# Transposes and scores in turns on TensorE, in the attention part of an attention and mixture-of-experts kernel

## The chip, the core and the metric

One Trainium2 chip, one of its cores. The metric is the device time of one execution in microseconds (us). Times of a single instruction are in nanoseconds (ns) where marked. The engines are TensorE (PE, with its weight loads shown apart as PEld), VectorE (DVE), ScalarE (ACT), GpSimd (POOL) and SyncE (SP, which issues DMA transfers). Each engine runs its own program in order and waits on semaphores for the others.

## The reference

```python
def _attn_ref(q, k, v):                       # 2 x 8 heads, seq 1152, head_dim 64
    q_pool = q.reshape(B, H, S // 2, 2, D).mean(axis=3)
    scores = scale * np.matmul(q_pool, k.transpose(0, 1, 3, 2))
    scores = scores - np.max(scores, axis=-1, keepdims=True)
    attn = np.exp(scores)
    attn = attn / (np.sum(attn, axis=-1, keepdims=True) + 1e-09)
    return np.matmul(attn, v)

def reference(...):
    x = attention output as (1152 tokens, 512)
    x = _moe_ref(x, ...)     # 8 experts, each token to one of them, with capacity
    return _moe2_ref(x, ...) # 8 experts, all tokens through all, gates balanced 8 times
```

Only the attention part is touched by the change. There are 16 heads, each with 576 pooled queries, 1152 keys and a head dimension of 64.

## The kernel before

The program has three sections: attention over 16 heads, the first mixture of experts, the second. In attention the 576 queries of a head are cut into five tiles of 128 rows (the last has 64 that count), and the 1152 keys into three chunks of 384 columns. Work proceeds in slots, one for each tile t = 0 to 4 of a head g, and every engine runs its own list for a slot:

- PE: three times three transposes of 128x128 (`turn_probs`, L1036) turn the probabilities of tile t, one chunk c after another, into PSUM. Then come the scores of the tile two slots ahead (`scores`, L1026): for each chunk two matmuls of 384 columns. Then `misc` (in slot 3 `turn_out`, L1066, for the head before) and `beside`, pieces of the product with the values (`values`, L1051).
- ACT: for each chunk a copy of the transposed probabilities out of PSUM (`p_hi`, L517), and behind the three copies the exponential of the next tile over all 1152 columns (`exps`, L524). In slots 0 and 2 `evac_ot` (L540) stands ahead of the copies.
- DVE: for each chunk a subtraction that makes the low part of the copied probabilities (`p_lo`, L727), and right behind it the move of a chunk of scores out of PSUM with its running minimum (`move_scores`, L718). In slot 3 `finish` follows.
- POOL splits keys, queries and values of the next head into high and low parts.

The order of the work is that of the code; there is no scheduler. The waits that tie the engines are these. A chunk of transposes of tile t waits for the exponential of tile t (`exp_done`) and for the low part of the chunk three earlier (`pl_done`), since three PSUM banks are used in turn. The copy waits for its chunk of transposes (`pt_ready`), the low part for the copy (`ph_done`). A chunk of scores waits until the chunk four earlier has been moved (`s_moved`), since four banks are used in turn. The exponential waits for the moves of its tile. In ACT's program:

```python
                    for c in range(NC):
                        p_hi(g, v, t, c)
                    if not (last and t == QT - 1):
                        exps(*ahead(g, v, t, 1))
```

The heads are run by `over_heads`: heads 0 and 1 written out, heads 2 to 13 in a loop with four heads in a pass, heads 14 and 15 written out.

Of the kernel before, what the change touches and what calls it, by code (L numbers as in the profile page):

```python
# [13 lines left out]
def build_attention_moe_moe(nc, q, k, v, moe_w_gate, moe_w1, moe_w2, moe2_w_gate, moe2_w1, moe2_w2, out, CAP):  # L14
# [17 lines left out]
    NC = S // CH  # L32
# [24 lines left out]
    with ctx:  # L57
# [175 lines left out]
        def ahead(g, v, t, n):  # L233
            return (g, v, t + n) if t + n < QT else (g + 1, (v + 1) % 4, t + n - QT)
# [45 lines left out]
        def is_last(g):  # L280
            return isinstance(g, int) and g == G - 1
# [727 lines left out]
        def _(pe):  # L1009
            mm = nc.tensor.matmul  # L1010

            def scores(g, v, t, c):
                u = v % 2
                if t == 0 and c == 0:
                    pe.wait_ge(qs_done, g + 1)
                    if not is_first(g):
                        pe.wait_ge(ks_done, 2 * g)
                if t == 0 and is_first(g):
                    pe.wait_ge(k0_done, c + 1)
                if t == 2 and c == 0:  # L1020
                    if not (isinstance(g, int) and g < 2):
                        pe.wait_ge(misc_free, g - 1)
                elif not (is_first(g) and t == 0):
                    pe.wait_ge(s_moved, SCH * g + NC * t + c - (2 if t == 1 else 3))
                for i in (0, 1):
                    last = mm(psum[:, s_bank(t, c), 0:CH], qs[u][i][:, t * P:(t + 1) * P],  # L1026
                              ksp[u][:, c * CH:(c + 1) * CH], start=(i == 0), stop=(i == 1))
                last.then_inc(s_ready, 1)

            def turn_probs(g, v, t, c):  # L1030
                m = chunk(v, t, c)
                pe.wait_ge(exp_done, QT * g + t + 1)
                if not (is_first(g) and m < TBANKS):
                    pe.wait_ge(pl_done, SCH * g + NC * t + c - TBANKS + 1)
                for j in range(JC):
                    last = nc.tensor.transpose(psum[:, BPT + m % TBANKS, j * P:(j + 1) * P],  # L1036
                                               prob[buf(v, t)][:, (c * JC + j) * P:(c * JC + j + 1) * P], ident[:, :])
                last.then_inc(pt_ready, 1)
# [37 lines left out]
            def beside(g, v, t, part):  # L1076
                if BESIDE[t][part] is None:
                    return
                if t >= 2:
                    values(g, v, 0, *BESIDE[t][part])  # L1080
                elif not is_first(g):
                    values(g - 1, (v - 1) % 4, 1, *BESIDE[t][part])

            def misc(g, v, t):
                if t == TURN and is_last(g):
                    pe.wait_ge(s_moved, SCH * G - NC)
                    prefix(0)
                if t == TURN and not is_first(g):
                    turn_out(g - 1)
# [14 lines left out]
            def head(g, v):  # L1104
                last = is_last(g)
                for t in range(QT):
                    nxt = not (last and t >= QT - 2)
                    for c in range(NC):
                        turn_probs(g, v, t, c)
                    for c in range(NC):  # L1110
                        if nxt:
                            scores(*ahead(g, v, t, 2), c)
                    misc(g, v, t)
                    beside(g, v, t, 0)
                    beside(g, v, t, 1)

            pe.wait_ge(consts, 16)
            for t in (0, 1):
                for c in range(NC):
                    scores(0, 0, t, c)  # L1120
            over_heads(pe, head)
            LV = (G - 1) % 4
            values(G - 1, LV, 1, 0, VSTEPS)
# [210 lines left out]
```

## Time and profile before

| | before |
|---|---|
| median of 3 runs | 1380.02 us (1377.36 to 1382.0) |
| the profiled execution, its time | 1380.57 us |
| the profiled execution, its span | 1378.8 us |
| first transposes of attention / those of slot 0 of head 15 | 22.32 us / 278.77 us from the span's start |
| PE busy over the span | 1312.7 us (95%) |

The profile is one execution. A span is the time from the first to the last instruction. A row of a timeline gives the start of a run of like instructions, how long it lasts, its engine, the line of code, the operation, what it writes and reads and how many there are. In brackets stand the engine's idle time ahead of it and what ended it. Runs of matmuls overlap at their edges, since one begins before the last has drained.

### The profile page before, as it was taken

To read this page: it belongs to the slowest core of one execution; us is meant where nothing else is said; L and a number is where in the kernel's file an instruction comes from. 1 tells how busy PE (TensorE), PEld (TensorE's weight loads), DVE (VectorE), ACT (ScalarE), POOL (GpSimd) and SP (SyncE) were. 2 spreads that over 40 slices of the span, in tenths; PEclk is the share of its full clock that TensorE was granted. 3 is DMA by queue.
4 is the path that set the end of the run, shared out by engine and by line. 5 is a ranking of instruction groups with operands and counts; after the bars stand their busy time and mean duration, and the time that the engine had idled before them with its cause. 6 is when DMAs were issued, how large, how long until landed. Compare 5 with 4: busy or idle time off the path is not lost.

```text
span 1378.8 us, 22483 instructions
## 1 busy us (share of the span) xinstructions
PE 1312.7 (95%) x7812; PEld 1227.3 (89%) x7812; DVE 518.6 (38%) x1321; ACT 502.2 (36%) x1029; POOL 490.0 (36%) x406
## 2 busy tenths in 40 slices
PE   4999999966999999799999999999999999999999
PEld 3998989966999999689899999999999999999998
DVE  4998989971222222414512222221112111211221
ACT  3777777763455545211311312312212212213111
POOL 5465555429577767401401402302202202203200
PEclk9999999987999999799999999999999999999999
DMA  6733333127556664400200300200201101100001
GB/s 147 216 96 87 86 87 86 57 96 249 185 163 205 209 203 152 135 0 1 92 32 0 122 0 26 96 0 30 91 0 59 62 0 61 61 0 0 0 0 68
DMA packets 61080, 112.44 MB, mean 82 GB/s; under 512 B 5727, under 2 KB 15523, under 8 KB 61032
## 3 DMA queue, kind: packets, MB, share of 16 engines
q1 hardware_dynamic: 52936, 94.92, 23.0%
q10 hardware_dynamic: 6624, 12.39, 2.9%
q0 software_dynamic: 1472, 4.54, 1.0%
q8 instruction: 23, 0.38, 0.1%
q14 instruction: 25, 0.20, 0.0%
HBM read 97.86 MB, written 14.16 MB: 81 GB/s over the span
## 4 chain that ended last, share of the span: by engine, by line
PE 89%; ACT 3%; DVE 3%; issue 2%; DMA 2%; POOL 0%; SPq 0%; DVEq 0%; ACTq 0%; POOLq 0%
PE psum L1168 36%; PE psum L1181 29%; PE psum L1200 7%; PE psum L1036 5%; PE psum L1026 4%; PE psum L1051 4%; PE psum L1066 1%; ACT acts L517 1%; ACT small L524 1%; ACT raw L524 1%; PE psum L1213 1%; PE psum L1158 1%; DMA raw<-in_k_dram 1%; PE psum L1131 0%; DVE acts L727 0%
## 5 line engine op out<-in xcount | busy, mean ns | idle before, releaser
L1168 PE MATMUL psum<-acts,wsplit 128*128 128x384 f32 (+1 forms) x3072 | 518.9, 328 | 2.5 <-issue 1.5
L1168 PEld LDWEIGHTS psum<-acts,wsplit 128*128 128x128 f32 x3072 | 508.8, 190 | 5.1 <-issue 2.0
L1181 PE MATMUL psum<-wsplit,acts 128*128 128x512 f32 x1728 | 397.6, 390 | 0.0
L1181 PEld LDWEIGHTS psum<-wsplit,acts 128*128 128x128 f32 x1728 | 323.9, 188 | 66.1
L447 POOL TENSOR_TENSOR wsplit<-raw,wsplit 128x512 fp32r<-128x512 f32 x128 | 162.5, 1297 | 497.7 <-ACT wsplit L517 497.7
L621 ACT ACTIVATE acts<-psum 128x384 fp32r<-128x384 f32 (+1 forms) x256 | 120.7, 471 | 574.5 <-PE psum L1168 573.9
L866 DVE SCALAR_TENSOR_TENSOR acts<-psum,acts 128x384 fp32r<-128x384 f32 (+1 forms) x256 | 136.2, 532 | 376.9 <-ACT acts L621 376.6
L452 POOL TENSOR_TENSOR wsplit<-raw,wsplit 128x512 fp32r<-128x512 f32 x128 | 161.0, 1296 | 135.0 <-ACT wsplit L517 135.0
L517 ACT ACTIVATE wsplit<-raw 128x512 fp32r<-128x512 f32 (+1 forms) x259 | 155.5, 623 | 89.2 <-PE psum L1181 75.2
L998 DVE SCALAR_TENSOR_TENSOR x<-psum,pr,x 128x512 f32<-128x512 f32 x63 | 47.3, 752 | 293.5 <-PE psum L1181 293.5
L517 ACT ACTIVATE acts<-psum 128x384 fp32r<-128x384 f32 (+2 forms) x282 | 116.2, 457 | 82.6 <-PE psum L1036 50.6
L727 DVE TENSOR_TENSOR acts<-psum,acts 128x384 fp32r<-128x384 f32 (+1 forms) x240 | 122.4, 511 | 17.3 <-ACT acts L517 10.2
L1026 PE MATMUL psum<-wsplit,acts 128*128 128x384 f32 x480 | 106.9, 359 | 17.4 <-DVE acts L827 12.1
L1200 PE MATMUL psum<-acts,wsplit 128*128 128x288 f32 x768 | 114.1, 300 | 0.0
L1200 PEld LDWEIGHTS psum<-acts,wsplit 128*128 128x128 f32 x768 | 103.1, 188 | 0.0
L1026 PEld LDWEIGHTS psum<-wsplit,acts 128*128 128x128 f32 x480 | 82.4, 194 | 18.2 <-POOL ebase L404 12.0
L1051 PE MATMUL psum<-acts,wsplit 128*128 128x256 f32 (+1 forms) x576 | 90.4, 297 | 0.9 <-DVE acts L727 0.9
L1051 PEld LDWEIGHTS psum<-acts,wsplit 128*128 128x128 f32 x576 | 83.3, 188 | 1.1 <-DVE acts L727 1.1
L371 POOL TENSOR_TENSOR small<-small 128x576 f32<-128x576 f32 x16 | 22.6, 1410 | 111.9 <-PE psum L1026 91.8
L1036 PE MATMUL psum<-ident,raw 128*128 128x128 f32 x360 | 48.6, 276 | 6.7 <-DVE acts L727 3.8
L1036 PE MATMUL psum<-ident,small 128*128 128x128 f32 x360 | 49.0, 279 | 4.5 <-ACT small L524 2.7
L524 ACT ACTIVATE small<-small,low 128x1152 f32<-128x1152 f32 x40 | 50.5, 1262 | 3.0 <-DVE small L718 3.0
(119 smaller groups left out, 721.4 us busy)
## 6 DMA issues: line engine op xcount, KB each, us to landing
raw<-in_moe_w_dram SPq DMA_DIRECT2D x64, 1024.0 KB, 5.1
raw<-in_k_dram SPq DMA_DIRECT2D x32, 288.0 KB, 5.7
small<-in_q_dram SPq DMA_DIRECT2D x30, 288.0 KB, 4.3
small<-in_v_dram SPq DMA_DIRECT2D x16, 288.0 KB, 5.6
slots_in<-zero SPq DMA_DIRECT2D x1, 4608.0 KB
small<-slots_in ACTq DMA_DIRECT2D x8, 576.0 KB, 4.7
slots_out<-small ACTq DMA_DIRECT2D x7, 576.0 KB, 6.9
out_dram<-x ACTq DMA_DIRECT2D x9, 256.0 KB, 2.5
```

Source lines behind the costliest of these rows:

```text
L447: pool.tensor_tensor(w1s[1][:, :, fs], raw1[hf][:, :, rsl], w1s[0][:, :, fs].bitcast(F32), ALU.subtract).then_inc(lo_done, 1)
L452: pool.tensor_tensor(w2s[1][:, f, :], raw2[f // (FC // 2)][:, f % (FC // 2), :], w2s[0][:, f, :].bitcast(F32), ALU.subtract).then_inc(lo_d ...
L517: nc.scalar.activation(out, in_, ACT.Copy).then_inc(s, 1)
L621: nc.scalar.activation(hs[0][:, f, 0:w], psum[:, f % HBANKS, 0:w], ACT.Relu).then_inc(h_hi, 1)
L727: nc.vector.tensor_tensor(pts[r][1][:, js, col:col + qw(t)], psum[:, BPT + m % TBANKS, 0:CH].rearrange("p (j n) -> p j n", j=JC)[:, :, 0:q ...
L866: nc.vector.scalar_tensor_tensor(hs[1][:, f, 0:w], psum[:, f % HBANKS, 0:w], 0.0, hs[0][:, f, 0:w].bitcast(F32), ALU.max, ALU.subtract).th ...
L1026: last = mm(psum[:, s_bank(t, c), 0:CH], qs[u][i][:, t * P:(t + 1) * P], ksp[u][:, c * CH:(c + 1) * CH], start=(i == 0), stop=(i == 1))
L1036: last = nc.tensor.transpose(psum[:, BPT + m % TBANKS, j * P:(j + 1) * P], prob[buf(v, t)][:, (c * JC + j) * P:(c * JC + j + 1) * P], iden ...
L1051: last = mm(psum[:, BPV, 0:GW[r]], vsp[v % 2][:, j, :], pts[r][i][:, j, :], start=(n == 0), stop=(n == VSTEPS - 1))
L1168: last = mm(psum[:, f % HBANKS, 0:w], w1s[a][:, c, f * P:(f + 1) * P], src[z][:, c, cols], start=(i == 0), stop=(i == 3 * DC - 1))
L1181: last = mm(psum[:, bank, :], hs[a][:, f, t0:t0 + P], w2s[z][:, f, :], start=(i == 0), stop=(i == 3 * FC - 1))
L1200: last = mm(psum[:, BY + c % 2, 0:CAP], w2s[a][:, f, c * P:(c + 1) * P], hs[z][:, f, 0:CAP], start=(i == 0), stop=(i == 3 * FC - 1))
```

## The change

In the loop over a slot on PE, the separate loop over the chunks of scores is merged into the one over the chunks of transposes. PE now makes the three transposes of chunk 0, the scores of chunk 0, the three transposes of chunk 1, and so on. What follows in the slot, and the programs of all other engines, are as before.

```diff
                     for c in range(NC):
                         turn_probs(g, v, t, c)
-                    for c in range(NC):
                         if nxt:
                             scores(*ahead(g, v, t, 2), c)
                     misc(g, v, t)
```

The order on PE in slot 1 of head 0 before the change is shown first. `ident,small` and `ident,raw` are transposes of probabilities (the buffers of the tiles lie in small and raw), `wsplit,acts` are scores. The waits of an instruction stand in brackets.

```order
L1036 MATMUL psum<-ident,small 128x128 [waits pl_done,exp_done]
L1036 MATMUL psum<-ident,small 128x128 x2
L1036 MATMUL psum<-ident,small 128x128 [waits pl_done,exp_done]
L1036 MATMUL psum<-ident,small 128x128 x2
L1036 MATMUL psum<-ident,small 128x128 [waits pl_done,exp_done]
L1036 MATMUL psum<-ident,small 128x128 x2
L1026 MATMUL psum<-wsplit,acts 128x384 [waits s_moved]
L1026 MATMUL psum<-wsplit,acts 128x384
L1026 MATMUL psum<-wsplit,acts 128x384 [waits s_moved]
L1026 MATMUL psum<-wsplit,acts 128x384
L1026 MATMUL psum<-wsplit,acts 128x384 [waits s_moved]
L1026 MATMUL psum<-wsplit,acts 128x384
```

The same slot on PE after the change:

```order
L1036 MATMUL psum<-ident,small 128x128 [waits pl_done,exp_done]
L1036 MATMUL psum<-ident,small 128x128 x2
L1026 MATMUL psum<-wsplit,acts 128x384 [waits s_moved]
L1026 MATMUL psum<-wsplit,acts 128x384
L1036 MATMUL psum<-ident,small 128x128 [waits pl_done,exp_done]
L1036 MATMUL psum<-ident,small 128x128 x2
L1026 MATMUL psum<-wsplit,acts 128x384 [waits s_moved]
L1026 MATMUL psum<-wsplit,acts 128x384
L1036 MATMUL psum<-ident,small 128x128 [waits pl_done,exp_done]
L1036 MATMUL psum<-ident,small 128x128 x2
L1026 MATMUL psum<-wsplit,acts 128x384 [waits s_moved]
L1026 MATMUL psum<-wsplit,acts 128x384
```

The transposes of chunk 1 now stand behind one chunk of scores, those of chunk 2 behind two; the scores of chunk 0 stand ahead of six transposes that they followed. The same instructions with the same waits are there, and the lists of ACT, DVE, POOL and SP are unchanged.

## Rows read from the trace of the kernel before

**Rows 1.** The page: PE's busy time, and its granted clock in 40 slices.

```profile
PE 1312.7 (95%) x7812; PEld 1227.3 (89%) x7812; DVE 518.6 (38%) x1321; ACT 502.2 (36%) x1029; POOL 490.0 (36%) x406
...
PEclk9999999987999999799999999999999999999999
```

**Rows 2.** Busy time by stretch: stretch, length, PE, PEld, DVE, ACT, POOL, clock, DMA.

```profile
168.00:222.00 54.00, 51.23 (x374) 49.30 (x373) 48.11 (x153) 40.09 (x84) 28.67 (x22) 1.00 0.35 86
...
228.60:245.27 16.67, 16.38 (x123) 16.09 (x122) 15.47 (x52) 12.82 (x27) 9.22 (x9) 1.00 0.37 89
```

**Rows 3.** Timeline of PE, head 12.

```profile
228.60 1.15 PE L1036 MATMUL psum<-ident,small 128*128 128x128 f32 x9
229.50 1.30 PE L1026 MATMUL psum<-wsplit,acts 128*128 128x384 f32 x6
230.65 1.33 PE L1051 MATMUL psum<-acts,wsplit 128*128 128x320 f32 x8
231.82 1.16 PE L1036 MATMUL psum<-ident,small 128*128 128x128 f32 x9
...
235.33 1.15 PE L1036 MATMUL psum<-ident,raw 128*128 128x128 f32 x9
...
238.39 1.20 PE L1036 MATMUL psum<-ident,raw 128*128 128x128 f32 x9 [0.29 <-ACT raw L524]
...
242.39 1.15 PE L1036 MATMUL psum<-ident,small 128*128 128x128 f32 x9
...
245.27 0.93 PE L1036 MATMUL psum<-ident,small 128*128 128x128 f32 x7
```

**Rows 4.** Timeline of ACT, slots 2, 3 and 4 of the same head.

```profile
235.86 1.25 ACT L517 ACTIVATE acts<-psum 128x384 fp32r<-128x384 f32 x3
236.98 1.27 ACT L524 ACTIVATE raw<-raw,low 128x1152 f32<-128x1152 f32 x1
...
238.98 1.26 ACT L517 ACTIVATE acts<-psum 128x384 fp32r<-128x384 f32 x3 [0.64 <-PE psum L1036]
...
242.92 0.98 ACT L517 ACTIVATE acts<-psum 128x192 fp32r<-128x192 f32 x3 [1.46 <-PE psum L1036]
...
243.80 1.25 ACT L524 ACTIVATE small<-small,low 128x1152 f32<-128x1152 f32 x1
```

**Rows 5.** Timeline of DVE, slot 2 of the same head.

```profile
237.34 0.55 DVE L727 TENSOR_TENSOR acts<-psum,acts 128x384 fp32r<-128x384 f32 x1
...
238.34 0.55 DVE L727 TENSOR_TENSOR acts<-psum,acts 128x384 fp32r<-128x384 f32 x1
```

**Rows 6.** Timeline, start of head 6 (slot 0 begins at 123.85).

```profile
127.50 0.56 DVE L727 TENSOR_TENSOR acts<-psum,acts 128x384 fp32r<-128x384 f32 x1 [2.51 <-issue]
...
130.20 0.55 PE L1036 MATMUL psum<-ident,raw 128*128 128x128 f32 x3 [0.52 <-DVE acts L727]
...
130.78 0.49 ACT L517 ACTIVATE acts<-psum 128x384 fp32r<-128x384 f32 x1 [0.58 <-PE psum L1036]
```

**Rows 7.** Timeline of PE: slots of heads 0, 1 and 15.

```profile
22.32 2.18 PE L1036 MATMUL psum<-ident,small 128*128 128x128 f32 x9 [0.37 <-ACT small L524]
...
26.32 0.88 PE L1036 MATMUL psum<-ident,small 128*128 128x128 f32 x6
...
39.08 1.15 PE L1036 MATMUL psum<-ident,small 128*128 128x128 f32 x9
...
278.77 1.15 PE L1036 MATMUL psum<-ident,raw 128*128 128x128 f32 x9
...
290.12 1.37 PE L1036 MATMUL psum<-ident,raw 128*128 128x128 f32 x9 [0.16 <-ACT raw L524]
```

**Rows 8.** What PE waited for in the run: total us, times, longest.

```profile
PE psum L1036 <- DVE acts L727: 5.4, 11, 0.8
...
PE psum L1036 <- ACT raw L524: 2.9, 9, 0.8
PE psum L1036 <- ACT small L524: 2.7, 9, 0.4
```

## The prediction

> **What bounds the kernel now.** The page first: TensorE (PE) is busy for 95% of the span and its granted clock is full nearly throughout [rows 1]. The edit touches only the attention section, so the stretch 168 to 222 us comes next: PE is busy there for 51.2 of 54 us, VectorE (DVE) for 48.1, ScalarE (ACT) for 40.1 [rows 2]. All three are near their limit, so neither a busy share nor the name of the busiest engine decides; what matters is which chain of waits closes each slot. For that I read the timeline of PE through one undisturbed head, 228.60 to 245.27 us [rows 3]. Write T for the transposes of a tile (L1036), S for the scores of the tile two slots ahead (L1026), V for the value product (L1051). The starts of T cut the head into slots 0 to 4 of 3.22, 3.51, 3.06, 4.00 and 2.88 us, together 16.67 us.
>
> Most slots are closed by PE's own work: T starts as V's last matmul drains. Slot 2 is not. PE sits idle for 0.29 us before the T at 238.39, until ACT's L524. L524 is the exponential of the tile that T reads, and it stands in ACT's program behind the three copies (L517) of the previous tile's transposes. So there is a loop through the slot: T, copies, exponential, next T. In slot 2 it reads [rows 4]: T starts at 235.33; the first copy starts at 235.86 (+0.53); the three copies take until the exponential starts at 236.98 (+1.12, 0.37 each); the next T starts at 238.39 (+1.41). Sum 3.06 us, exactly slot 2. The other slots have little slack against 3.06: 0.16, 0.45, 0.94; slot 4 has shorter copies, (243.80 - 242.92)/3 = 0.29 each [rows 4], so its loop is 0.53 + 0.88 + 1.41 = 2.82 against 2.88. A lengthening of this loop is therefore nearly all paid.
>
> DVE also works in the order T's copy, then a chunk of scores; a pair of both takes 1.00 us (237.34 to 238.34) [rows 5], three pairs 3.0 us, below every slot but 4, where its first operation is shorter.
>
> **The change, part by part.** It adds, removes and lengthens no instruction. PE has the same 9 transposes and 6 score matmuls in a slot; nothing changes on ACT, DVE, POOL or SP, and no DMA moves.
>
> *What moves later.* Chunk 0 of T stays first. Chunk 2 of T now has two chunks of S in front of it. From rows 3, 9 transposes take 229.50 - 228.60 = 0.90 us from start to start, so a chunk of T is 0.30; 6 score matmuls take 230.65 - 229.50 = 1.15, so a chunk of S is 0.38. Chunk 2 of T therefore starts at 2 x (0.30 + 0.38) = 1.36 us into the slot, before it was 0.60. From a chunk's start to its copy's start it is 0.53 [rows 4], so the last copy can start at 1.89; before, ACT itself was the limit and it started at 0.53 + 2 x 0.37 = 1.27. The new loop is 1.36 + 0.53 + 0.37 + 1.41 = 3.67 us.
>
> *A little more.* Where T had to wait, its first copy comes later: 238.39 to 238.98 is 0.59, not 0.53 [rows 3, 4], and with a chunk alone 130.20 to 130.78 is 0.58 [rows 6]. Nearly every T will now start out of a wait, also in slots that used to run on without a gap. I add 0.07 for it: 3.74, and with the rounding of the single rows I use 3.75 us. In slot 4 the last copy takes 0.29: 1.36 + 0.53 + 0.29 + 1.41 = 3.59, without the 0.07, since T(4) follows a slot that PE fills.
>
> *The new head.* Slots 0, 1 and 2 become 3.75 each (PE's own work there, 3.2, 3.5 and 2.8, is hidden in the loop, and the difference is new idle time ahead of T). Slot 3 keeps 4.00, because turn_out (L1066) and V fill it. Slot 4 becomes 3.59. Sum 11.25 + 4.00 + 3.59 = 18.84 us, against 16.67: 2.17 more for a clean head.
>
> *What is given back.* Scores come earlier, for chunk 0 by 0.60 us. The work behind them is DVE's, and DVE is no longer late. With p the start of a slot, its first copy-subtraction can start at about 1.05, the first move then follows, and pair c is ready at most at 2.05, 3.05, 4.05; the next slot asks for it at 3.75 + 1.05. The transposes of the next slot need the first of them by 3.75 and the last by 3.75 + 1.36, so DVE closes no slot. This absorbs what DVE costs today. At 127.50 DVE starts after 2.51 us of idle time that ends on nothing in the profile ("issue"); PE waits for it at 130.20 [rows 6], and the head is 2.5 us longer; it happens twice, at the start of two passes of the loop over heads. DVE will reach that point some 0.3 us before the next T instead of 1.1 us behind it, and the slack of its later pairs hides the rest. So I take all 14 heads from 39.08 to 278.77 us [rows 7] at 18.84: 263.8, against 239.69 now: **+24.1**.
>
> *The ends.* Head 0 runs from 22.32 to 39.08 [rows 7]. Its slots 1 to 4 (12.76 us) become 3 x 3.75 + 3.59 = 14.84: +2.1. Its slot 0 starts at the lower level of the clock (nine transposes take 2.18 us there, 1.15 later), so the loop's growth of 0.61 counts about twice: +1.2. Head 15 has S in three slots only. They take 290.12 - 278.77 = 11.35 us now, since a routing step on DVE delays one; three loops are 11.25: 0. Behind it nothing but the start time moves. Sum: 24.1 + 2.1 + 1.2 = **+27.4 us**.
>
> The profiled execution took 1380.57 us, 0.5 above the median of 1380.02. I forecast 1380.0 + 27.4, about **1407.5 us**.
>
> **What alternating could cost PE itself.** Two more switches from S to T and two more from T to S stand in each slot. T to S at 228.60/229.50 and V to T at 231.82 (V's drain ends at 230.65 + 1.33 = 231.98) start before the previous matmul has drained [rows 3], so I take a switch at nothing. The trace has no S directly followed by a T that did not wait; the upper bound is that each waits for the drain of S: 229.50 + 1.30 - 230.65 = 0.15 us, 0.30 in a slot.
>
> The Trainium skill speaks on both sides here. "TensorE: Matmul & The Clock Gate", Part 2, says that weight loads are pulled ahead of matmuls in flight; by that the switch is free. The same page, Part 3 ("The mechanism", on what overlaps), says that a load overlaps only with matmuls of another row group; by that every switch drains. The V-to-T row goes with the first, and no row here has S to T.
>
> **Rivals.**
> - *Each S-to-T switch drains* (the second rule). Price 0.30 us in 75 slots: +22, so about 1430. For it: no row of this very switch. Against it: V to T, the same kind of switch, overlaps. Chance 0.10.
> - *Faster: DVE's waits were the price, and they go.* PE waits ahead of T for DVE 5.4 us and for ACT 2.9 + 2.7 us in the run [rows 8]. If moving scores forward removed all of it, the time would be 1380 - 11 = 1369. It decides at the slack of the loop: the last copy may come at most some 0.16 us later in slot 0 and not at all in slot 2. I find 0.6 later. Chance 0.03.
> - *No change*, 1380: the exponential would have to be released by something that does not sit behind the third copy, so that T's later chunks matter to nobody. The 3.06 us of slot 2 speak against it, since the chain adds up to the slot. Chance 0.05.
> - *The clock drops.* New gaps of up to 1 us ahead of T could take PE to half its clock; the 16.4 us of PE work in each of 14 heads [rows 2] would double, to 1600 us. But PE stays busy for some 16.4 of 18.8 us [rows 2], and a gap of 0.52 us [rows 6] falls in a stretch that rows 1 show at full clock. Chance 0.02.
> - *The loop as worked out*, 1398 to 1416: 0.80.
>
> **The numbers.** The likeliest case by itself spans 1398 to 1416: 0.1 us in 75 slots is 7.5 us, either way. The whole range reaches up towards the draining switches and leaves out the rest: 1396 to 1424. A measurement of this kernel tells 0.3% (4 us) from no change. Slower by more: 0.80 + 0.10 + 0.02 = 0.92; same 0.05; faster 0.03.
>
> **What would show it.** In the profile after: a T to S to T pattern with clean heads of 18.8 us and slots 0 to 2 all near 3.75; PE idle ahead of T, ended by L524 and not by L727, in four of five slots; ACT waiting for L1036 between its copies, 0.68 us apart; the exponential starting 2.3 us into a slot, before 1.65; DVE busy for some 82% of a head (15.47 us of 18.84). Wrong if slots stay at 3.2 and 3.5 (ACT's third copy then was not waited for), if pairs of T and S take more than 0.68 us (a switch costs), or if T waits for L727 (DVE closes the loop).

## The result and the profile after

| | before | after |
|---|---|---|
| median | 1379.54 us (1377.36 to 1382.0, 4 runs) | 1404.45 us (1403.63 to 1405.54, 4 runs) |
| the profiled execution: time, span | 1380.57, 1378.8 us | 1404.2, 1402.4 us |

The ratio is 1.0181, with a 95% interval of 1.0162 to 1.02. The change makes the kernel 24.9 us slower; 27.4 were forecast, and 1404.45 lies inside the range.

PE's busy time and the granted clock of the changed kernel, from the page (compare [rows 1]):

```profile
PE 1317.1 (94%) x7812; PEld 1219.5 (87%) x7812; DVE 513.4 (37%) x1321; ACT 515.5 (37%) x1029; POOL 489.9 (35%) x406
...
PEclk9999999996999999899999999999999999999999
```

The clock is as full as it was. The timeline of PE through one head of the changed kernel (start, length, engine, line; x3 is a chunk of transposes, x2 one of scores):

```profile
247.37 0.55 PE L1036 MATMUL psum<-ident,small 128*128 128x128 f32 x3 [0.48 <-ACT small L524]
247.68 0.59 PE L1026 MATMUL psum<-wsplit,acts 128*128 128x384 f32 x2
248.11 0.49 PE L1036 MATMUL psum<-ident,small 128*128 128x128 f32 x3
248.35 0.60 PE L1026 MATMUL psum<-wsplit,acts 128*128 128x384 f32 x2
248.79 0.49 PE L1036 MATMUL psum<-ident,small 128*128 128x128 f32 x3
249.03 0.60 PE L1026 MATMUL psum<-wsplit,acts 128*128 128x384 f32 x2
249.47 1.33 PE L1051 MATMUL psum<-acts,wsplit 128*128 128x320 f32 x8
251.09 0.55 PE L1036 MATMUL psum<-ident,small 128*128 128x128 f32 x3 [0.29 <-ACT small L524]
...
254.81 0.55 PE L1036 MATMUL psum<-ident,raw 128*128 128x128 f32 x3
...
258.53 0.55 PE L1036 MATMUL psum<-ident,raw 128*128 128x128 f32 x3 [0.87 <-ACT raw L524]
...
262.47 0.49 PE L1036 MATMUL psum<-ident,small 128*128 128x128 f32 x3
...
265.97 0.55 PE L1036 MATMUL psum<-ident,small 128*128 128x128 f32 x3 [0.48 <-ACT small L524]
```

Slots 0 to 4 now read 3.72, 3.72, 3.72, 3.94 and 3.50 us, together 18.60, where [rows 3] gave 3.22, 3.51, 3.06, 4.00 and 2.88, together 16.67. Three quite different amounts of PE work now end in the same 3.72 us: the mark of a loop of waits that is longer than all of them. The loop can be read from ACT's timeline in slot 0 of the same head:

```profile
247.96 0.49 ACT L517 ACTIVATE acts<-psum 128x384 fp32r<-128x384 f32 x1 [0.36 <-PE psum L1036]
248.63 0.49 ACT L517 ACTIVATE acts<-psum 128x384 fp32r<-128x384 f32 x1 [0.19 <-PE psum L1036]
249.31 0.49 ACT L517 ACTIVATE acts<-psum 128x384 fp32r<-128x384 f32 x1 [0.19 <-PE psum L1036]
249.70 1.25 ACT L524 ACTIVATE small<-small,low 128x1152 f32<-128x1152 f32 x1
250.85 0.19 ACT L524 ACTIVATION_READ_ACCUMULATOR small<-small,low 128x1 f32 x1
```

ACT stands idle for 0.19 us ahead of the second and of the third copy, each time for PE's transposes. The third chunk starts at 248.79 (+1.42), its copy at 249.31 (+0.52), the exponential at 249.70 (+0.39), the next transposes at 251.09 (+1.39): 3.72.

What PE waited for in the whole run (compare [rows 8]):

```profile
PE psum L1036 <- ACT small L524: 14.9, 25, 1.5
PE psum L1036 <- ACT raw L524: 14.7, 24, 1.5
...
PE psum L1036 <- DVE acts L727: 0.4, 1, 0.4
```

The waits for the exponential went from 5.6 to 29.6 us, by 24.0. The waits for DVE's low parts fell from 5.4 to 0.4, so the two together grew by 19.0. The rest of the loss stands in PE's busy time, which went from 1312.7 to 1317.1 us though its instructions are the same: the two make 23.4 of the 23.6 us by which the spans differ. The loop shows in both. When a T starts out of a wait, the last matmul of V ahead of it drains with nothing beside it; when T follows at once, the two overlap (231.98 - 231.82 = 0.16 us in [rows 3]). The T at 254.81 shows no idle time at all, since V ends there (253.19 + 1.63), and yet it starts 1.39 us behind its exponential (253.42), like the others.

### The profile page after: what moved, and what is told of

Read it like the earlier page. It is cut to its first block, busy times and chain, and to the rows that moved or that the text cites. A ratio compares the mean times of both kernels' runs of the same rounds, so it can differ in the third digit from the quotient of the medians.

```text
span 1402.4 us, 22483 instructions
## 1 busy us (share of the span) xinstructions
PE 1317.1 (94%) x7812; PEld 1219.5 (87%) x7812; DVE 513.4 (37%) x1321; ACT 515.5 (37%) x1029; POOL 489.9 (35%) x406
## 4 chain that ended last, share of the span: by engine, by line
PE 88%; ACT 5%; issue 3%; DVE 2%; DMA 2%; POOL 0%; ACTq 0%; SPq 0%; DVEq 0%; POOLq 0%
PE psum L1167 36%; PE psum L1180 28%; PE psum L1199 7%; PE psum L1036 7%; PE psum L1026 5%; PE psum L1051 3%; ACT small L524 2%; ACT raw L524 2%; PE psum L1066 1%; PE psum L1212 1%; PE psum L1157 1%; ACT acts L517 1%; DMA small<-in_q_dram 1%; DMA wgr<-in_moe_w_gate_dram 0%; PE psum L1138 0%
## 5 line engine op out<-in xcount | busy, mean ns | idle before, releaser
L1180 PEld LDWEIGHTS psum<-wsplit,acts 128*128 128x128 f32 x1728 | 323.7, 188 | 66.3
L517 ACT ACTIVATE acts<-psum 128x384 fp32r<-128x384 f32 (+2 forms) x282 | 128.7, 457 | 108.7 <-PE psum L1036 75.0
L1026 PE MATMUL psum<-wsplit,acts 128*128 128x384 f32 x480 | 144.9, 385 | 17.5 <-POOL ebase L404 13.3
L727 DVE TENSOR_TENSOR acts<-psum,acts 128x384 fp32r<-128x384 f32 (+1 forms) x240 | 122.5, 512 | 53.0 <-ACT acts L517 52.7
L1026 PEld LDWEIGHTS psum<-wsplit,acts 128*128 128x128 f32 x480 | 74.3, 195 | 18.4 <-POOL ebase L404 13.3
L1036 PE MATMUL psum<-ident,small 128*128 128x128 f32 x360 | 61.3, 280 | 14.9 <-ACT small L524 14.9
L1036 PE MATMUL psum<-ident,raw 128*128 128x128 f32 x360 | 60.0, 277 | 15.1 <-ACT raw L524 14.7
L1036 PEld LDWEIGHTS psum<-ident,small 128*128 128x128 f32 x360 | 44.0, 141 | 26.0 <-ACT small L524 22.9
```

Source lines behind the costliest of these rows:

```text
L517: nc.scalar.activation(out, in_, ACT.Copy).then_inc(s, 1)
L727: nc.vector.tensor_tensor(pts[r][1][:, js, col:col + qw(t)], psum[:, BPT + m % TBANKS, 0:CH].rearrange("p (j n) -> p j n", j=JC)[:, :, 0:q ...
L1180: last = mm(psum[:, bank, :], hs[a][:, f, t0:t0 + P], w2s[z][:, f, :], start=(i == 0), stop=(i == 3 * FC - 1))
```

## The experiments

T0 stands for the transposes of chunk 0, S0 for the scores of chunk 0, and so on. Each edit is one or both of two: the order of the calls in PE's slot, and the place of the exponential in ACT's. Only e7 does something else and shortens the exponential. Each is set against the kernel before, measured in the same comparison.

| run | PE's slot | exponential stands | median, us | ratio to before (95%) |
|---|---|---|---|---|
| after | T0 S0 T1 S1 T2 S2 | behind copy 3 | 1404.45 | 1.0181 (1.0162 to 1.02) |
| e1 | T0 T1 S0 T2 S1 S2 | behind copy 3 | 1386.76 | 1.0045 (1.0031 to 1.0058) |
| e2 | T0 S0 T1 T2 S1 S2 | behind copy 3 | 1387.17 | 1.0058 (1.0044 to 1.0071) |
| e4 | S0 T0 T1 T2 S1 S2 | behind copy 3 | 1376.92 | 0.9978 (0.9968 to 0.9988) |
| e7 | as after, 768 columns in the exponential | behind copy 3 | 1387.93 | 1.0042 (1.0028 to 1.0056) |
| e3 | as after | ahead of copy 3 | 1375.28 | 0.9963 (0.995 to 0.9976) |
| e10 | as e3, once more | ahead of copy 3 | 1375.59 | 0.9969 (0.9959 to 0.998) |
| e8 | as after | ahead of copy 2 | 1419.57 | 1.0276 (1.026 to 1.0292) |
| e5 | as before | ahead of copy 3 | 1382.36 | 1.0005 (0.9996 to 1.0014) |
| e6 | as e4 | ahead of copy 3 | 1377.81 | 0.9977 (0.9967 to 0.9988) |
| e9 | as e1 | ahead of copy 3 | 1373.25 | 0.9955 (0.9943 to 0.9967) |

### e1 and e2: only one chunk of scores ahead of the third chunk

```diff
-                    for c in range(NC):
-                        turn_probs(g, v, t, c)
-                        if nxt:
-                            scores(*ahead(g, v, t, 2), c)
+                    for k, c in (("T", 0), ("T", 1), ("S", 0), ("T", 2), ("S", 1), ("S", 2)):
+                        if k == "T":
+                            turn_probs(g, v, t, c)
+                        elif nxt:
+                            scores(*ahead(g, v, t, 2), c)
```

For e2 the list is T0, S0, T1, T2, S1, S2.

> The order in a slot is T0 T1 S0 T2 S1 S2: only one chunk of scores stands ahead of the third chunk of transposes. Theory (the loop through the third copy and the exponential): the third chunk starts 1.04 us into the slot, the loop is 1.04 + 0.53 + 0.38 + 1.40 = 3.35 us; slots of about 3.35, 3.5, 3.35, 3.95 and 3.2 us, a head of 17.3 against 18.6 with full turns; total about 1384 (1380 to 1388). Rival (each additional switch between scores and transposes costs PE time): one of the two additional switches of the full turns is left, so half of the 24.5 us: 1392.

> The order in a slot is T0 S0 T1 T2 S1 S2. The third chunk stands where it stands in the run with T0 T1 S0 T2, so the loop theory expects the same time as that run within 2 us, about 1384, although the second chunk is now late too. If what counts is the second chunk (ACT idle between copies 0 and 1), this one is slower than the other by some us, up to 1392.

Both came out as the loop theory has it: 1386.8 and 1387.2, the bounds of the two overlap, and 5 us below what half of the loss would be. PE's timeline in e1, slots 0 and 1:

```profile
250.73 0.88 PE L1036 MATMUL psum<-ident,small 128*128 128x128 f32 x6
...
251.79 0.49 PE L1036 MATMUL psum<-ident,small 128*128 128x128 f32 x3
...
254.10 0.87 PE L1036 MATMUL psum<-ident,raw 128*128 128x128 f32 x6
```

The third chunk starts 1.06 us into the slot, and the slot is 3.37 long where full turns gave 1.42 and 3.72: 0.36 less and 0.35 less. It is the place of the third chunk that counts. Where the second stands makes little: a clean head takes 17.44 us in e2 and 17.31 in e1, and the medians differ by 0.4.

### e3 and e10: full turns, the exponential ahead of the third copy

```diff
                     for c in range(NC):
+                        if c == 2 and not (last and t == QT - 1):
+                            exps(*ahead(g, v, t, 1))
                         p_hi(g, v, t, c)
-                    if not (last and t == QT - 1):
-                        exps(*ahead(g, v, t, 1))
```

> Full turns as in the changed kernel on PE, but ACT makes the exponential of the next tile ahead of the third copy. Loop theory: the exponential now hangs on the second chunk, which starts at 0.68: 0.68 + 0.53 + 0.38 + 1.40 = 3.0 us, below PE's own work in most slots; PE sets the pace again with 16.4 to 16.7 us a head, and the late starts of DVE are hidden: total 1370 to 1378, faster than both kernels. Rival (switches cost, or the alternation itself): nothing changes on PE, so 1400 to 1405.

PE makes the same instructions in the same order as in the changed kernel, and the 24.9 us are gone, with 5 more. PE and ACT in slot 2 of a head of e3:

```profile
247.51 0.49 PE L1036 MATMUL psum<-ident,raw 128*128 128x128 f32 x3
...
249.10 1.25 ACT L524 ACTIVATE small<-small,low 128x1152 f32<-128x1152 f32 x1
...
250.50 0.55 PE L1036 MATMUL psum<-ident,small 128*128 128x128 f32 x3 [0.20 <-ACT small L524]
```

The exponential starts 1.59 us into the slot, the next transposes at 2.99, as worked out. This settles the case against the switches: they are all still there, and a slot that PE's own work fills is no longer than before the change (slot 1 of that head 3.50 us, 3.51 in [rows 3]). One part of the expectation failed: DVE's pause at the start of two passes is not hidden here. Heads 6 and 10 take 18.1 and 18.0 us beside 16.51 for a clean one, since slots that short have no slack to hide it in.

### e7: a shorter exponential

```diff
-                nc.scalar.activation(prob[b], prob[b], ACT.Exp, ...
+                nc.scalar.activation(prob[b][:, 0:2 * CH], prob[b][:, 0:2 * CH], ACT.Exp, ...
```

> Full turns as in the changed kernel, with ACT's order as it was, but the exponential covers only 768 of the 1152 columns: the exponential of the last 384 keys is left out. That takes 0.38 us out of the loop (the slope between a copy of 384 columns, 0.49, and the exponential of 1152, 1.25). Loop theory: slots 0 and 2 of 3.72 become 3.34, slot 1 becomes 3.55 (PE's own work), slot 4 3.12, a head 17.3 instead of 18.6 us; total about 1385 (1382 to 1389). Rival (PE's switches or DVE set the new slots): an ACT operation off the path gets shorter and the total stays at 1402 to 1405.

1387.9 us. The exponential takes 0.93 instead of 1.25 us, and the slot follows:

```profile
252.20 0.55 PE L1036 MATMUL psum<-ident,small 128*128 128x128 f32 x3 [0.16 <-ACT small L524]
...
254.53 0.93 ACT L524 ACTIVATE raw<-raw,low 128x768 f32<-128x768 f32 x1
...
255.60 0.55 PE L1036 MATMUL psum<-ident,raw 128*128 128x128 f32 x3
```

This is slot 0 of a head: 255.60 - 252.20 = 3.40 against 3.72, 0.32 less, the same 0.32 that the exponential lost (I had put it at 0.38). From its start to the next transposes it is 254.53 to 255.60, 1.07 us, where it was 1.39. Slot 2 falls by more, to 3.34, since its T now starts without a wait, which gives back the 0.06 of a late start. Slot 1 is filled by PE's own work (3.56). The exponential of an engine that is busy for three quarters of the section (54.5 of 74 us in the changed kernel, from 210 to 284) sets the slot.

### e8: the exponential earlier still

The edit is that of e3 with `c == 1`.

> Full turns, the exponential ahead of the second copy. The loop through T shrinks to 2.3 us, but now two copies, two low parts and two moves of DVE stand behind each exponential, and the last move releases the next one: 1.35 + 0.52 + 1.0 + 1.0 + 0.06 = 3.9 us. Theory: DVE's chain closes the slot, about 3.9 us each, a head of 19.5, total 1415 to 1425. Rival (the earlier the exponential the better): 1375 or less.

1419.6, slower than anything else, as worked out. There is a second loop, and it now closes four of the five slots: ACT's exponential waits for the last move of DVE, which waits for copies that stand behind the exponential before. ACT's timeline in e8:

```profile
240.61 1.26 ACT L524 ACTIVATE small<-small,low 128x1152 f32<-128x1152 f32 x1 [0.85 <-DVE small L718]
...
244.56 1.26 ACT L524 ACTIVATE small<-small,low 128x1152 f32<-128x1152 f32 x1 [1.46 <-DVE small L718]
```

244.56 - 240.61 is 3.95 us from one exponential to the next; 3.9 was expected. The five intervals of this head are 3.89, 3.97, 3.32, 3.95 and 3.89, together 19.02 (19.5 expected); the 3.32 lies behind the half-wide tile, where DVE's subtractions are shorter.

### e4: one chunk of scores ahead of the transposes

> The order in a slot is S0 T0 T1 T2 S1 S2: one chunk of scores moves ahead of the transposes, into the idle time in which PE waits for the exponential. Transposes stay together, so the loop stays 3.06 us. Loop theory: slot 2 loses its 0.29 us of idle time, about 16 x 0.29 = 4.6 us: total 1375 (1374 to 1380). Rival (any S directly ahead of a T costs its drain of 0.15): the gain is halved, 1377 to 1378, or none.

The time, 1376.9, lies in the range, but the reason that I gave for it is wrong. PE's timeline in e4, slot 2:

```profile
251.30 1.14 PE L1036 MATMUL psum<-ident,raw 128*128 128x128 f32 x9
...
254.36 1.20 PE L1036 MATMUL psum<-ident,small 128*128 128x128 f32 x9 [0.27 <-ACT small L524]
```

The slot still reads 3.06, and PE still waits 0.27 us in it. A loop that runs from T to T isn't shortened by what PE does between them. A clean head is 16.57 us instead of 16.67, at most 1.4 us in 14 heads. Heads 6 and 10, those with DVE's pause, take 18.69 and 18.61 instead of 19.15 and 19.02, 0.9 together. I have not located the rest of the 3 us, and this profile can't show it: its execution took 1379.76 us, 2.8 above the median of its runs.

### e5 and e6: the exponential early, transposes together

> PE's order as before the change (T0 T1 T2 S0 S1 S2); ACT makes the exponential ahead of the third copy. Loop theory: the loop shrinks from 3.06 to 2.7 us, slot 2 falls to PE's own 2.8 us and the waits for L524 vanish: a clean head of 16.4 instead of 16.67 us, total about 1376 (1374 to 1379). With turns and the same early exponential 1375.3 was measured; if alternating costs PE nothing, the two lie within 3 us of each other. Rival (alternation costs PE time that the early exponential only masks): this one is faster than the run with turns by more than 5 us.

> The order S0 T0 T1 T2 S1 S2 with the exponential ahead of the third copy. With S0 first and the old ACT order slot 2 still read 3.06 us, since the loop runs from T to T whatever PE does in it. Now the loop is 2.7 us: slot 2 goes to 2.8, a clean head to 16.3 us; total 1372 (1370 to 1376), the fastest of all. If slot 2 stays at 3.06 the loop is not what I take it for.

Both expectations failed: 1382.4, no change at all, and 1377.8, no better than e4. By the ratios e5 is also 5.8 us slower than e3, and not within 3; the rival, which had e5 faster, is out all the same. The wait for L524 did go, as it should. PE's timeline in e5, slot 3 of one head (from 241.08) and slot 2 of the next (from 255.07):

```profile
241.08 0.88 PE L1036 MATMUL psum<-ident,raw 128*128 128x128 f32 x6
...
242.15 0.52 PE L1036 MATMUL psum<-ident,raw 128*128 128x128 f32 x3 [0.19 <-DVE acts L727]
...
245.47 1.15 PE L1036 MATMUL psum<-ident,small 128*128 128x128 f32 x9
...
255.07 1.15 PE L1036 MATMUL psum<-ident,raw 128*128 128x128 f32 x9
...
257.75 0.87 PE L1036 MATMUL psum<-ident,small 128*128 128x128 f32 x6
```

Slot 2 is 2.68 us, 0.38 shorter than 3.06, and slot 3 is 4.39, 0.39 longer than 4.00. The gain is given back one slot later. The third chunk of transposes asks for its bank 0.6 us into slot 3, and the bank is free only when DVE has read the third chunk of slot 2 to make its low part (L727). ACT and DVE in e5, the third copy of slot 2 (which begins at 238.40) and that low part:

```profile
240.92 0.49 ACT L517 ACTIVATE acts<-psum 128x384 fp32r<-128x384 f32 x1
...
241.44 0.56 DVE L727 TENSOR_TENSOR acts<-psum,acts 128x384 fp32r<-128x384 f32 x1
```

The low part ends at 242.00, and the transposes that wait for it start at 242.15. Two things make it so late, and they are level within 0.03 us. The early exponential stands ahead of the third copy, which now starts 2.52 us into the slot, and a low part starts 0.52 behind its copy (235.86 to 236.38 in the kernel before): 241.44. And DVE's own three pairs of 1.0 us [rows 5] would have let it start at 241.41 (the move before it at 240.88, and 0.53). In the kernel before only the second bound was near: the third copy had ended at 237.11, 1.2 us ahead of the low part at 238.34. So a faster DVE alone would not bring the gain back; no run took the two apart. PE waits for L727 in e5 29 times, 9.8 us in all. In e6 it is the same: slot 2 is 2.68 and slot 3 4.30 us, with 27 waits for L727, 7.8 us in all.

### e9: both in one

The edits of e1 and e3 together.

> The order T0 T1 S0 T2 S1 S2 with the exponential ahead of the third copy. It joins what the earlier runs showed: the exponential hangs on the second chunk, which starts at 0.30, so the loop is 2.7 us; and the third chunk asks for its bank 1.0 us into the slot instead of 0.6, so DVE's three pairs of 1.0 us (which took back the gain where PE's order was left as before) have 0.4 us more. Theory: slot 2 reads 2.8 and slot 3 stays at 3.95, no wait for L727 within a slot, a clean head of 16.4 us, total 1372 (1370 to 1376). Rival (something else ate the gain of the early exponential): slot 2 short, slot 3 longer by as much, total 1378 to 1382.

> The kernel with full turns and the early exponential once more, beside the one above on the same chip: 1375, with a loop of 2.99 us in slot 2, so 0.2 us a head (3 us in all) slower than the one above.

1373.25, the fastest of all, 0.45% ahead of the kernel before, and 2.3 us below e10 in the same comparison (their intervals overlap, so the order of these two is likely and not proven; a clean head takes about 16.3 us in the one and 16.5 in the other). PE's timeline in e9, slots 2 and 3:

```profile
245.29 0.82 PE L1036 MATMUL psum<-ident,raw 128*128 128x128 f32 x6
...
247.98 0.88 PE L1036 MATMUL psum<-ident,small 128*128 128x128 f32 x6
...
249.04 0.52 PE L1036 MATMUL psum<-ident,small 128*128 128x128 f32 x3
...
251.93 0.82 PE L1036 MATMUL psum<-ident,small 128*128 128x128 f32 x6
```

Slot 2 is 2.69 as in e5, but slot 3 is 3.95 and not 4.39. The third chunk comes 1.06 us into the slot, at 249.04, when DVE has read the bank: the low part runs from 248.34 to 248.90. In e5 it came 1.07 us into the slot too, but out of a wait; here a chunk of scores fills that time. So what ate the gain of e5 was the late low part of the third chunk, and 0.4 us more of distance remove the wait. That it was late by DVE's pairs alone, as this expectation has it, is not shown. PE still waits for L727 11 times, 4.2 us in all; six of these stand at the start of heads 6 and 10.

## Why the prediction was right

- *What bounds the kernel.* Slot 2 was closed by the loop transposes, copies, exponential, transposes, at 3.06 us, and the rest had little slack. Shown: the loop's length is moved by the place of the third chunk (e1, e2), by the place of the exponential (e3) and by its length (e7), each time by as much as the edit moved it, within 0.06 us a slot.
- *What moves later.* The third chunk at 1.36 us, with 0.06 for the late start behind a wait: 1.42 measured. The three steps behind it were 0.53, 0.37 and 1.41, and measured 0.52, 0.39 and 1.39. The loop of 3.75 is 3.72.
- *The new head.* 18.84 forecast, 18.60 measured. Of the 0.24, 0.09 is in slot 4 (3.59 against 3.50), most of it because the half-wide last copy leads to the exponential in 0.22 (264.36 to 264.58) instead of the 0.29 that I took as a mean of three; 0.06 is in slot 3, and 0.09 in the other three.
- *The sum.* 14 heads from 41.98 to 303.16 us take 261.2, 21.5 more than before (24.1 forecast). Head 0 takes 19.5, 2.7 more (3.3 forecast). Its slot 0 grew from 4.00 to 4.73 us, by 0.7 where I had 1.2: the chunks start at 22.51, 23.85 and 24.93, so the pairs took 1.34 and 1.08 us, the second no longer twice 0.68. The granted clock reads 1.00 there in both profiles, so that this slow start is one of the clock is inferred from the 2.18 us alone. The three slots of head 15 take 11.30, no change, as said. This and a start later by 0.2 add up to 24.4; the spans differ by 23.6, so 0.8 is gained again behind this stretch, which I have not traced.
- *What is given back.* DVE's pause of 2.5 us at the start of two passes of the loop over heads is still there, and hidden as forecast. It now stands in slot 0 of head 6 like this, on DVE:

```profile
137.92 0.56 DVE L727 TENSOR_TENSOR acts<-psum,acts 128x384 fp32r<-128x384 f32 x1 [2.64 <-ACT acts L517]
```

  The copy that it is put down to was at hand long before: it started at 135.80. Heads 6 and 10 take 18.9 and 18.7 us, 0.1 to 0.3 above the clean 18.60; before the change they took 19.15 and 19.02, 2.4 above the clean 16.67.
- *The rivals.* A drain at each switch would have made a pair of chunks longer than 0.68 us. In the changed kernel 248.79 - 248.11 is 0.68. The loads of the transposes start while the scores (248.35 to 248.95) still run:

```profile
248.62 0.42 PEld L1036 LDWEIGHTS psum<-ident,small 128*128 128x128 f32 x3
```

  The rule of the Trainium skill that weight loads are pulled ahead of matmuls in flight ("TensorE: Matmul & The Clock Gate", Part 2) agrees with this trace. The one in its Part 3, by which a load overlaps only with another row group, does not hold for these matmuls, which use all 128 rows. The granted clock stayed full. That DVE's waits would go was right (5.4 to 0.4 us), but they were the small side of the account.

One sign was missed. I had PE idle ahead of T in four of five slots; the head above shows it in three, and the run has 49 such waits. Slot 1 is held by the loop too, but its wait is hidden beside the drain of V (the T at 254.81).

What I had underrated is this: a later third chunk does take away waits for DVE's low parts, as the rival said. In e5 that help is missing, and in e9 it is there without the price.

## What to carry to other kernels

When an engine runs its list in order, an operation that another engine waits for (here the exponential) also waits for everything listed ahead of it. Before delaying an instruction, follow its consumer's list to the next thing that somebody needs; a delay of 0.8 us in one third of the transposes cost 24.9 us through an operation that doesn't read them. When such a loop is shortened, look at once for the next one, a few tenths of a microsecond below: here the low part of the third chunk, held by the third copy and by DVE's three pairs alike, took all of the gain back until the order on PE was changed with it.

## What the runs showed of the hardware that was not expected

A chunk of three transposes, 0.30 us from start to start when more of its kind follow, took 0.24 when scores followed (248.11 to 248.35), and a chunk of scores ahead of transposes 0.44 instead of 0.38 (248.35 to 248.79). Only the sum, 0.68, is what the separate rows gave. And the pause on DVE comes at the same place of the program in all twelve kernels, ahead of the first low part of heads 6 and 10: 2.3 to 2.8 us, and 3.9 in e8. What it costs depends on the slack of the slots: 2.4 us a head before the change, 0.1 to 0.3 after it, 1.5 in e3. Its cause stays open, since no run varied it.
